# Two small constant columns moved in front of the query and key buffer

**Profiler page.** One profiled execution on the slowest core, in us unless ns is written; L12 is line 12 of the kernel. 1 busy time (PEld: TensorE's weight loads), 2 busy tenths in 40 slices (PEclk: granted clock), 3 DMA queues, 4 the chain that ended last, 5 costly groups with the idle time before them and its releaser, 6 DMA issues.

```text
span 896.6 us, 21338 instructions
## 1 busy us (share of the span) xinstructions
PE 881.1 (98%) x9264; PEld 866.3 (97%) x9264; DVE 430.9 (48%) x637; ACT 319.9 (36%) x505; POOL 221.2 (25%) x167
## 2 busy tenths in 40 slices
PE   5899999999999999999999999999999999999998
PEld 4899999999999999999999999999999999999998
DVE  6985555555555555555437633333333333323332
ACT  3643333333333233332336533333333333333332
POOL 4783343333333333333326600000000000000000
PEclk9999999999999999999999999999999999999999
DMA  7622122121212221222313301101100110110000
GB/s 266 230 83 78 48 69 72 52 84 55 66 48 66 61 66 48 78 66 61 124 37 124 107 1 37 36 1 37 37 21 17 37 36 2 36 37 1 18 19 19
DMA packets 23998, 53.34 MB, mean 59 GB/s; under 512 B 2656, under 2 KB 3040, under 8 KB 23904
## 3 DMA queue, kind: packets, MB, share of 16 engines
q1 hardware_dynamic: 23904, 51.98, 18.1%
HBM read 42.53 MB, written 9.44 MB: 58 GB/s over the span
## 4 chain that ended last, share of the span: by engine, by line
PE 98%; DVE 1%; issue 0%; ACT 0%; DVEq 0%
PE hid L607 45%; PE acc L627 44%; PE att L680 4%; PE att L656 3%; PE att L667 1%; PE att L643 1%; DVE h_t L437 0%; PE acc L656 0%; DVE wi_lo L524 0%; PE acc L643 0%; DVE hid L501 0%; ACT act_v L332 0%; DVE qk_in L456 0%; DVE x_lo L487 0%; ACT x_hi L363 0%
## 5 line engine op out<-in xcount | busy, mean ns | idle before, releaser
L607 PE MATMUL hid<-x_hi,wi_hi 128*128 128x256 f32 x1152 | 323.8, 281 | 4.9 <-DVE wi_lo L524 3.2
L627 PE MATMUL acc<-g_hi,wo_hi 128*128 128x256 f32 x1152 | 319.7, 278 | 0.0
L607 PE MATMUL hid<-x_lo,wi_hi 128*128 128x256 f32 x1152 | 319.2, 277 | 0.0
L607 PE MATMUL hid<-x_hi,wi_lo 128*128 128x256 f32 x1152 | 319.1, 277 | 0.0
L627 PE MATMUL acc<-g_lo,wo_hi 128*128 128x256 f32 x1152 | 318.1, 276 | 0.0
L627 PE MATMUL acc<-g_hi,wo_lo 128*128 128x256 f32 x1152 | 318.0, 276 | 0.0
L607 PEld LDWEIGHTS hid<-x_hi,wi_hi 128*128 128x128 f32 x1152 | 216.9, 188 | 12.3 <-issue 9.7
L607 PEld LDWEIGHTS hid<-x_hi,wi_lo 128*128 128x128 f32 x1152 | 217.2, 189 | 0.0
L607 PEld LDWEIGHTS hid<-x_lo,wi_hi 128*128 128x128 f32 x1152 | 217.0, 188 | 0.0
L627 PEld LDWEIGHTS acc<-g_hi,wo_hi 128*128 128x128 f32 x1152 | 216.3, 188 | 0.2 <-DVE g_lo L518 0.2
L627 PEld LDWEIGHTS acc<-g_lo,wo_hi 128*128 128x128 f32 x1152 | 216.3, 188 | 0.0
(11 more groups left out here) (68 smaller groups left out, 465.5 us busy)
## 6 DMA issues: line engine op xcount, KB each, us to landing
raw<-w_dram SPq DMA_DIRECT2D x32, 384.0 KB, 4.2
a_in<-alpha_dram SPq DMA_DIRECT2D x24, 258.5 KB, 3.0
qk_in<-k_dram SPq DMA_DIRECT2D x24, 256.0 KB, 2.6
qk_in<-q_dram SPq DMA_DIRECT2D x24, 256.0 KB, 2.7
v_in<-v_dram SPq DMA_DIRECT2D x24, 256.0 KB, 2.9
x_scratch<-o_sb SPq DMA_DIRECT2D x12, 384.0 KB, 3.6
qk_in<-x_scratch SPq DMA_DIRECT2D x12, 384.0 KB, 3.4
out_dram<-o_sb SPq DMA_DIRECT2D x11, 384.0 KB, 2.6
```

The source lines that it names most:

```text
L607: last = nc.tensor.matmul(hid[:, G % 2, sub * PT:(sub + 1) * PT], wt[:, f, s * P:(s + 1) * P], x[:, part % 2, f, :], start=(f == 0 and n = ...
L627: last = nc.tensor.matmul(acc[:, o, 0:PT], wt[:, 2 * j + sub, o * P:(o + 1) * P], g[:, G % GB, sub * PT:(sub + 1) * PT], start=(j == 0 and ...
```

**Starting point.**

| what | value |
|---|---|
| median of 3 runs | 898.37 us (896.48 to 898.80) |
| the profiled execution | 898.43 us, span 896.6 us |
| TensorE matmul busy | 881.1 us (98%) |
| TensorE weight load busy | 866.3 us (97%) |
| VectorE busy | 430.9 us (48%) |
| ScalarE busy | 319.9 us (36%) |
| GpSimd busy | 221.2 us (25%) |
| mean granted clock of TensorE | 0.998 |

**Computes.**

```python
for t in range(S):
    state = alpha[:, :, t, :, None] * state + einsum('bhd,bhe->bhde', k[:, :, t], v[:, :, t])
    y[:, :, t] = einsum('bhd,bhde->bhe', q[:, :, t], state)
h = y_as_rows @ w_in                                    # 3072 x 384 @ 384 x 2048
g = where(h >= 1, h, where(h <= -1, 0, (h + 1) ** 2 / 4))
h2 = (g @ w_out) @ w2_in
out = maximum(0.01 * h2, h2) @ w2_out
```

**Patch.** The constant column `half_bias` and the scratch column `warm`, one float32 a partition each at the end of the SBUF layout, become the first column of two tensors of eight float32 a partition (32 bytes each), declared before `qk_in`. The tensors between `qk_in` and `causal` move up by 64 bytes; `qk_in`, `v_in`, `k_n`, `score`, `state`, `decayed`, `x_hi`, `x_lo`, `act_v`, `g_f`, `g_hi`, `g_lo`, `o_sb`, `ident` and `causal` then begin at multiples of 128 bytes, where they began 64 bytes past one. `wi_hi`, `wi_lo`, `wo_hi`, `wo_lo`, `raw` and `a_in` stay where they are. No instruction is added or taken away.

```diff
         a_in = sb("a_in", [P, 2, SPAN + 1])
+        half_bias = sb("half_bias", [P, 8])[:, 0:1]
+        warm = sb("warm", [P, 8])[:, 0:1]
         qk_in = sb("qk_in", [P, 2 * 2 * TOK])
         v_in = sb("v_in", [P, 2, H * HEADW])
         h_t = sb("h_t", [P, SPAN + 1])
...
         ident = sb("ident", [P, P])
         causal = sb("causal", [P, P])
-        half_bias = sb("half_bias", [P, 1])
-        warm = sb("warm", [P, 1])
```

**Predicted.** The prediction took TensorE to bound the kernel, busy for 881.1 of 896.6 us, and summed 898.4 + 0. It forecast 898 us, with 893 to 902 us for 8 times in 10.

**Outcome.** The edit cost 4.8% of the run time.

The changed kernel took 941.89 us (median of 4 runs, 940.17 to 942.30) against 898.26 us for the kernel before (4 runs on the same chip): ratio 1.0483, 95% interval 1.0470 to 1.0496. It is 43.6 us slower. The profiled spans tell the same, 940.2 against 896.6 us. The granted clock is 0.998 in both, and the order of instructions is the same on every engine.

The account below looks back on a forecast made before the run.

Parts of the forecast that it names:

- TensorE sets the end: Whole kernel: TensorE bounds it, busy 881.1 of 896.6 us, and the chain that ended last is 98% TensorE.
- Nothing else moves: Other engines and TensorE's waits: shorter operations elsewhere only wait longer; new addresses shift the waits a few tenths of a us at most.
- The three waits of TensorE that it counted: Places where TensorE waits for others: 7.1 + 3.2 + 1.7 = 12.0 us in all.
- The change can reach the end only if a matmul streams faster on a multiple of 128 bytes: Matmuls streaming x or g: only a faster stream from such a start could change the time; spacing now 113.3 ns.
- the + 0 of the sum: Whole kernel: the change adds nothing to the 898.4 us.
- The 16 cycles beyond the columns are a fixed cost of changing weights, whatever the address: Steady matmul stretch: 272 cycles for 256 columns; the 16 extra were expected to be a fixed cost for every matmul.
- The strongest way to the other side: All 6912 up and down matmuls save 6.7 ns each, 46 us, for 852 us; chance of over 0.3% faster 0.25.
- A chance of 0.08 for slower: Whole kernel: the chance given to a time slower by over 0.3%, against 0.25 for faster and 0.67 for within 0.3%.

**Why the prediction was wrong.**

The prediction added nothing to the 898.4 us of the kernel before and left 0.08 for a slower kernel. The main cause of the loss: the change moved the streamed operands by 64 bytes and left the weights where they were. That took the distance from weights to stream from 192 to 256 bytes beyond a multiple of 512, and at this distance the up and down matmuls start every 120.0 ns instead of every 113.3 ns, 288 cycles at 2.4 GHz instead of 272 for 256 columns, with the granted clock at 1.00 in that stretch of both. Over all 6912 of them, summed from start to start, that is 43.5 us, practically the whole loss of 43.6. The alignment to 128 bytes is not what counts: with the weights moved by 64 bytes too, so that the distance was 192 again while x and g began on multiples of 128, the kernel took 898.20 us; with weights, x and g all 64 bytes past a multiple of 128, at distance 256, it took 942.44 us.

- **TensorE sets the end: right.** It was 98% of the chain that ended last before and after, 89% in the up and down matmuls alone, and its busy time grew by the 43.6 us by which the span grew.
- **Nothing else moves: right.** The three waits of TensorE that it counted add up to 7.0 + 3.1 + 1.7 = 11.8 us after, 12.0 before, and a fourth of 1.0 us, which it left out, is the same in both; VectorE, ScalarE and GpSimd changed by at most 1.3 us of busy time, and their surplus went into waiting.
- **The change can reach the end only if a matmul streams faster on a multiple of 128 bytes: this step failed, and with it the + 0 of the sum.** The spacing of the up and down matmuls, taken as unchanged at 113.3 ns, became 120.0. The step looked at the start address of the stream alone, and in one direction alone. A matmul of this kernel has two operands in the memory, and a weight load runs beside every matmul (weight loads were busy 97% of the span). The diff moved one of the two and not the other. What changes between the kernels is their relation, and that can get worse as well as better.
- **The 16 cycles beyond the columns are a fixed cost of changing weights, whatever the address: wrong, and this put the term at nothing.** The number was read rightly, 272 cycles for 256 columns, but it isn't fixed. It is 16 cycles at distance 192 and 32 at 256, and the run with everything from the queries on moved by 128 bytes (distance 320) has some 27: 117.8 ns on average in layer two, 283 cycles.
- **The strongest way to the other side named 6.7 ns for each of the 6912 matmuls: right in size and wrong in sign.** It priced what the 16 cycles would save if the address removed them. The address added as many, and that the two sizes agree is luck: nothing in the working priced an added cycle, and at distance 320 some 11 are added and not 16.
- **A chance of 0.08 for slower was too small.** The reason given for no change rested on one spacing at one placement, which can't tell a fixed cost from one that depends on the placement. With that open, nothing in the rows made a gain three times as likely as a loss.

The change of one operand alone shows that each kind of matmul pays for its own distance. With only g moved to the distance of after, the up matmuls settled at 113.3 ns and the down matmuls at 120.0 ns in one kernel, which took 917.91 us against 898.75 for the kernel before beside it.

On the pages: the Trainium skill, "TensorE: Matmul & The Clock Gate", section "Back-to-back issue gap", gives the isolated gap between matmuls at full clock as the columns divided by 2.4 GHz plus 2.5 ns, 262 cycles for 256 columns, and says that in a stream of weight loads and matmuls both set the spacing. Each matmul here has its own weight load, and the trace shows more than 262 cycles: 272 at the best placement seen and 288 at that of the change. The Trainium skill, "SBUF — State Buffer", section "SBUF: two separate sides", says of the engines that only the port pair shared by VectorE and GpSimd causes contention and that TensorE never waits on anyone. As far as other engines go the trace agrees: from 500 to 850 us of the kernel before every start came 113 or 114 ns behind the last, while VectorE was busy for 121.88 and ScalarE for 125.11 of the 350 us. TensorE's own two operands do cost each other time: the runs show 113.3 or 120.0 ns by the distance between them.

What stays open: why one distance costs more than another. That the read of the next weights and the read of the stream meet in the same part of the memory fits the runs, but no run shows the memory itself. Nor can the runs tell a matmul's own weights from the next ones, which are loaded beside it, since all weight slices lie at the same place beyond a multiple of 512 bytes. The pattern doesn't repeat after 128 bytes (113.3 ns at 192, 117.8 at 320), and a multiple of 512 makes no difference; no run tried whether it repeats after 256, or whether a distance exists at which the 16 cycles vanish.

**What to carry to other kernels.**

Where matmuls follow each other without a wait and each has its own weights, work out the distance between streamed operand and weights before moving a buffer, and treat an insertion between the two as a possible change to every matmul, even when it adds no instruction; here one shape of matmul showed this. Read the spacing from start to start in a steady stretch: cycles beyond the columns may be the price of the placement. Then try a few placements, moving one operand in steps of 32 or 64 bytes, rather than align everything to a round number: here the round distance was the slowest of those that held for all matmuls, 942 against 926 and 898 us.

**What the runs showed of the hardware.**

- The spacing of matmuls with 128 weight columns and 256 streamed columns in this four-byte type depended on the place of the stream behind the weights: 113.3 ns at 192 bytes beyond a multiple of 512, 120.0 at 256, 117.8 at 320. A shift of 64 bytes alone was worth 4.8% of the kernel.
- Moving both by the same 64 bytes changed nothing: 898.20 and 942.44 us against 898.26 and 941.89. The attention's matmuls, whose operands moved together in the change, kept their times too (75.0 us from start to start in both).
- A matmul's pace reaches beyond it. When up matmuls at 113.3 ns and down matmuls at 120.0 ns took turns, the first four or so of the up and the first eight of the down ran off their own pace after each switch. Over a round of 36 the two cancelled: 4.20 us, as 18 x 113.3 + 18 x 120.0 ns.
- With x at 288 and g at 352 bytes the spacing was uneven, between 115 and 125 ns from one start to the next in layer two; with both at 192 it was 113 or 114 throughout, at 256 it was 120, and at 320 it stayed between 117 and 119.
